# First pair of a fused MoE kernel: rows put together earlier, nine output pieces among its products, weights' low halves on VectorE, last group in halves

**Trace summary.** One profiled execution on the slowest core, in us unless ns is written; L12 is line 12 of the kernel. 1 busy time (PEld: TensorE's weight loads), 2 busy tenths in 40 slices (PEclk: granted clock), 3 DMA queues, 4 the chain that ended last, 5 costly groups with the idle time before them and its releaser, 6 DMA issues.

```text
span 607.1 us, 10788 instructions
## 1 busy us (share of the span) xinstructions
PE 598.5 (99%) x3709; PEld 496.1 (82%) x3709; DVE 464.9 (77%) x752; ACT 295.0 (49%) x585; POOL 309.2 (51%) x369
## 2 busy tenths in 40 slices
PE   8999999999899999999999999999999999999997
PEld 5999988887688888888888888888887888888886
DVE  7888563574878877877877877788887887877895
ACT  4654433134544445345345335335776566556540
POOL 5654320699743755455446446326776745544200
PEclk9999999999999999999999999999999999999999
DMA  8766330002301110210010110100101110010004
GB/s 325 270 239 201 132 133 2 3 2 71 112 1 52 53 53 22 83 53 28 26 53 26 28 52 27 53 26 2 36 18 53 52 53 26 28 28 0 1 0 157
DMA packets 18172, 39.16 MB, mean 65 GB/s; under 512 B 1984, under 2 KB 9792, under 8 KB 18112
## 3 DMA queue, kind: packets, MB, share of 16 engines
q1 hardware_dynamic: 18112, 38.40, 18.9%
HBM read 36.01 MB, written 2.38 MB: 63 GB/s over the span
## 4 chain that ended last, share of the span: by engine, by line
PE 96%; DVE 2%; ACT 1%; issue 1%; DMA 0%; DVEq 0%
PE bank L2005 40%; PE bank L1958 32%; PE bank L1724 8%; PE bank L1699 8%; PE bank L1977 2%; PE bank L1758 2%; PE bank L1802 1%; PE bank L1805 1%; PE bank L1792 1%; PE bank L1777 1%; ACT q_a_t L1125 0%; PE bank L1795 0%; DMA wu_sb<-wu_rows 0%; DVE bank L1578 0%; DVE w_pow L1304 0%
## 5 line engine op out<-in xcount | busy, mean ns | idle before, releaser
L2005 PE MATMUL bank<-w_lo,w_hi 128*128 128x512 f32 x729 | 185.9, 390 | 0.0
L1026 POOL TENSOR_TENSOR a_lo<-staging,a_hi 128x512 fp32r<-128x512 f32 (+3 forms) x96 | 98.4, 1036 | 148.2 <-ACT a_hi L1214 137.1
L2005 PEld LDWEIGHTS bank<-w_lo,w_hi 128*128 128x128 f32 x729 | 136.8, 188 | 28.6 <-DVE acc L1591 0.3
L1236 ACT ACTIVATE t_most<-bank 128x512 f32<-128x512 f32 x110 | 65.8, 598 | 58.4 <-PE bank L1958 56.2
L2005 PE MATMUL bank<-w_hi 128*128 128x512 f32 x351 | 91.8, 390 | 0.0
L1254 ACT ACTIVATE w_lo<-bank 128x512 fp32r<-128x512 f32 x81 | 48.0, 598 | 85.3 <-DVE bank L1609 53.9
L2005 PEld LDWEIGHTS bank<-w_hi 128*128 128x128 f32 x351 | 65.9, 188 | 13.7
L1591 DVE TENSOR_TENSOR acc<-bank,acc 128x512 f32<-128x512 f32 x86 | 58.6, 685 | 24.0 <-PE bank L2005 23.9
L1578 DVE SCALAR_TENSOR_TENSOR bank<-bank,t_most 128x512 f32<-128x512 f32 x92 | 63.9, 695 | 16.2 <-PE bank L1958 13.4
L1958 PE MATMUL bank<-x_hi,a_hi 128*128 128x512 f32 x171 | 67.0, 392 | 0.9 <-ACT t_most L1236 0.8
L1958 PE MATMUL bank<-x_hi,a_lo 128*128 128x512 f32 x171 | 66.7, 390 | 0.0
(11 more groups left out here) (179 smaller groups left out, 1155.6 us busy)
## 6 DMA issues: line engine op xcount, KB each, us to landing
staging<-weights SPq DMA_DIRECT2D x40, 384.0 KB, 3.6
rkv_in<-rkv_n SPq DMA_DIRECT2D x10, 640.0 KB, 5.4
rk_in<-rk_t SPq DMA_DIRECT2D x12, 512.0 KB, 5.3
staging<-weights SPq DMA_DIRECT2D x4, 768.0 KB, 8.9
out<-acc SPq DMA_DIRECT2D x9, 256.0 KB, 2.0
p_bc<-p_normalised SPq DMA_DIRECT2D x2, 768.0 KB, 4.8
staging<-p_normalised SPq DMA_DIRECT2D x2, 768.0 KB, 5.5
rkv_in<-rkv_n SPq DMA_DIRECT2D x2, 448.0 KB, 5.7
```

Source lines behind the costliest of these rows:

```text
L1026: pool.tensor_tensor(new, src, high.bitcast(F32), ALU.subtract).then_inc(sem["alo"], 1)
L1236: act.activation(t_tile(number), bank[:, bank_of(q, i), :], ACT.Copy, scale=float(sign)).then_inc(sem["copied"], 1)
L2005: last = pe.matmul(bank[:, at, :], v_parts[a][q % 2][:, f * DM + k * P:f * DM + (k + 1) * P], tiles[c][number % H_RING], start=(begins and ...
```

**Old kernel.**

| what | value |
|---|---|
| median time of 3 runs | 609.09 us (608.8 to 609.15) |
| the profiled execution's own time | 609.05 us |
| its span | 607.1 us |
| TensorE matmul busy | 598.5 us (99%), 3709 matmuls |
| VectorE busy | 464.9 us (77%) |
| ScalarE busy | 295.0 us (49%) |
| GpSimd busy | 309.2 us (51%) |
| share of TensorE in the chain that ended last | 96% |
| granted TensorE clock | 1.0 |

**Computes.**

```python
x = attention(r, k, v, w, u)               # decayed linear attention, 1536 tokens x 384
p = domain_probs / (domain_probs.sum(-1, keepdims=True) + 1e-09)
out = 0
for e in range(4):                         # four experts, F = 1024
    out += p[:, e:e+1] * (np.maximum(x @ w1[e], 0) @ w2[e])
h = out @ w_in                             # 384 -> 2048
return (h * sigmoid(1.702 * h)) @ w_out    # 2048 -> 384
```

**Patch.**

- `STEPS - KEPT_BACK`: the output pieces of steps 29 and 30, which stood ahead of the first product, now stand among the first pair's products as those of step 31 did: nine pieces instead of three (`OUTPUTS_AT`). Products 13 and 14 of the first pair change places (`FIRST_ORDER`, `done`).
- GpSimd puts together six row blocks (high plus low) as soon as their chunks are there; VectorE puts together the other three (`last_blocks`) after the last chunk. Before, GpSimd did four and VectorE five, from step 24 on. The high and low parts of the row sums come one or two steps earlier.
- The high parts of the first pair's weights are made by ScalarE at steps 28 and 29; the low parts by VectorE (`first_low`) at steps 29 and 30, no longer by GpSimd.
- The very last group is done in two halves of 256 columns in two banks, with an evacuation and a store each (`pieces_of`).

```diff
-OUTPUTS_AT, LASTS_AT = (0, 0, 1, 2, 3, 3), (33, 33.5, 34)
+KEPT_BACK = 3
+OUTPUTS_AT, LASTS_AT = (1, 2, 3, 4, 5, 6, 7, 8, 9), (56, 56.5, 57)
+FIRST_ORDER = (0, 1, 2, 3, 4, 5, 6, 7, 8, 9, 10, 11, 12, 14, 13)
-ROWS_HIGH = {JOIN + 1: (0,), JOIN + 2: (1, 2), JOIN + 3: (3,), JOIN + 4: (4, 5), JOIN + 5: (6, 7)}
-ROWS_LOW = {JOIN + 2: (0, 1), JOIN + 3: (2,), JOIN + 4: (3, 4), JOIN + 5: (5,), JOIN + 6: (6, 7)}
-FORM_BLOCKS = (1, 2, 2, 3, 5, 5, 5, 5, 5, 5, 5, 5, 5)
+ROWS_HIGH = {JOIN: (0,), JOIN + 1: (1, 2), JOIN + 2: (3, 4), JOIN + 3: (5, 6, 7)}
+ROWS_LOW = {JOIN + 1: (0,), JOIN + 2: (1, 2, 3), JOIN + 3: (4, 5), JOIN + 4: (6, 7)}
+FIRST_WEIGHTS = {STEPS - 4: (0, 1), STEPS - 3: (2, 3, 4)}
+FIRST_LOWS = {STEPS - 3: (0, 1), STEPS - 2: (2, 3, 4)}
+LEFT_AT = JOIN + 4
+EARLY_BLOCKS, LATE_BLOCKS = tuple((k, n) for n in range(BLOCKS - 1) for k in range(KT)), tuple((k, BLOCKS - 1) for k in range(KT))
+FORM_BLOCKS = (0, 1, 1, 1, 2, 2, 3, 3, 3, 3, 3, 3, 3)
...
 # WRITTEN["tensor"]
-        "o30.2 p0.0 o31.0 o31.1 p0.1 p0.2 p0.3 p0.4 p0.5 p0.6 p0.7 p0.8 o31.2 p0.9 p0.10 p0.11 p0.12 p0.13 p0.14 p1.0 "
-        "p1.1 g0.1.0 p1.2 p1.3 g0.1.1 p1.4 p1.5 g0.1.2 p1.6 p1.7 g0.2.0 p1.8 g0.2.1 p1.9 p1.10 g0.2.2 p1.11 g0.0.0 "
-        "p1.12 g0.0.1 p1.13 g0.0.2 p1.14",
+        "p0.1 o29.0 o29.1 p0.2 p0.3 p0.4 o29.2 o30.0 p0.5 o30.1 p0.6 o30.2 p0.7 p0.8 o31.0 o31.1 p0.9 o31.2 p0.10 "
+        "p0.11 p0.12 p0.14 p0.13 p1.0 p1.1 p1.2 g0.1.0 p1.3 p1.4 g0.1.1 p1.5 p1.6 g0.1.2 p1.7 p1.8 g0.2.0 p1.9 p1.10 "
+        "g0.2.1 p1.11 p1.12 g0.2.2 g0.0.0 p1.13 g0.0.1 p1.14 p2.0 g0.0.2",
...
 # WRITTEN["vector"]
-        "j0.8 z0.0 z0.1 z0.2 j0.10 j0.11 j0.12 m0.0 m0.1 m0.2 l0.0 j0.13 l0.1 l0.2 j0.14 j1.1 m0.3 m0.4 m0.5 j1.3 "
+        "j0.8 m0.1 z0.0 z0.1 z0.2 j0.10 j0.11 j0.12 m0.2 l0.0 j0.13 j0.14 m0.3 l0.1 l0.2 j1.1 l0.3 m0.4 e0.1.0 j1.3 "
...
+        def pieces_of(q, n, k):
+            at = KEPT[k] if kept(n, k) else shared_bank(q, n, k)
+            if (q, n, k) == (ALL_PAIRS - 1, *GROUPS[-1]):
+                return (at, slice(0, NB // 2)), (LEFT, slice(NB // 2, NB))
+            return ((at, slice(0, NB)),)
...
+        def done(q, i):
+            return PRODS[q] + (i if q else FIRST_ORDER.index(i)) + 1
...
-            for k, n in ((0, 1), (0, 0), (2, 0), (1, 0)):
-                pool.wait_ge(sem["xlo"], CH)
+            for k, n in EARLY_BLOCKS:
+                pool.wait_ge(sem["xlo"], (n + 1) * NB // P)
...
-            for piece in range(len(PIECES)):
-                weight_low(0, piece)
             second_low(0)
...
+            def last_blocks():
+                dve.wait_ge(sem["xlo"], CH)
+                for k, n in LATE_BLOCKS:
+                    cols = slice(n * NB, (n + 1) * NB)
+                    dve.tensor_tensor(blocks0[k, n], x_hi[:, k, cols].bitcast(F32), x_lo[:, k, cols].bitcast(F32),
+                                      ALU.add).then_inc(sem["blockv"], 1)
...
+            def first_low(piece):
+                dve.wait_ge(sem["ahi"], piece + 1)
+                first, last = PIECES[piece]
+                new, high = (x[:, 0, first * P:last * P].rearrange("p (i n) -> p i n", n=P) for x in (a_lo, a_hi))
+                src = plain_weight(0, first) if first >= SUMS else a_sum[:, first:last]
+                dve.tensor_tensor(new, src, high.bitcast(F32), ALU.subtract).then_inc(sem["alo"], 1)
...
-                    if j - 1 not in EARLY and j < STEPS - 1:
+                    if j - 1 not in EARLY and j <= STEPS - KEPT_BACK:
                         output(j - 1)
```

More of the change, by code:

```diff
@@ L110 @@
 )
-BARE = {"take": (3, 9, 15, 18, 24, 30), "join": (6, 12, 21, 27, 33, 36, 39, 44, 52), "gate": (24, 30, 36.5, 48, 56, 61),
-        "high": (25, 31, 38, 49, 57, 62), "low": (34, 35, 41, 52.5, 60, 65), "leave": ()}
+BARE = {"take": (4, 16, 28, 34, 46, 58), "join": (12, 24, 42, 54, 63, 66, 69, 72, 75), "gate": (45, 57, 66, 72, 75, 78),
+        "high": (46, 58, 67, 73, 76, 79), "low": (49, 61, 70, 76, 79, 82), "leave": ()}
 SUMS_AT = tuple(2 + 3 * i for i in range(SUM_STEPS))
-OUTPUTS_AT, LASTS_AT = (0, 0, 1, 2, 3, 3), (33, 33.5, 34)
+KEPT_BACK = 3
+OUTPUTS_AT, LASTS_AT = (1, 2, 3, 4, 5, 6, 7, 8, 9), (56, 56.5, 57)
 PIECES_AT = (10, 20, 32, 41, 44)
 SECOND_AT = 55
+FIRST_ORDER = (0, 1, 2, 3, 4, 5, 6, 7, 8, 9, 10, 11, 12, 14, 13)
 PIECES = ((0, 4), (4, 8), (8, 12), (12, 14), (14, 15))
@@ L622, in pairs @@
             order = []
-            for i in range(PRODUCTS):
-                order += [("output", STEPS - 2 + n // KT, n % KT) for n, at in enumerate(OUTPUTS_AT) if at == i]
+            for place, i in enumerate(FIRST_ORDER):
+                order += [("output", STEPS - KEPT_BACK + n // KT, n % KT) for n, at in enumerate(OUTPUTS_AT) if at == place]
                 order.append(("product", 0, i))
@@ L844, in _ @@
             for n, k in GROUPS:
-                sp.wait_ge(sem["evac"], LEAVES[ALL_PAIRS - 1, n, k] + 1)
-                sp.dma_start(out[k * P:(k + 1) * P, n * NB:(n + 1) * NB], blocks1[k, n]).then_inc(s_store, 16)
-            sp.wait_ge(s_store, 16 * BLOCKS * KT)
+                for i, (_, cols) in enumerate(pieces_of(ALL_PAIRS - 1, n, k)):
+                    sp.wait_ge(sem["evac"], LEAVES[ALL_PAIRS - 1, n, k] + i + 1)
+                    sp.dma_start(out[k * P:(k + 1) * P, n * NB:(n + 1) * NB][:, cols], blocks1[k, n][:, cols]).then_inc(s_store, 16)
+            sp.wait_ge(s_store, 16 * (BLOCKS * KT + 1))
         @block.gpsimd
@@ L974, in form @@
                 else:
-                    pool.wait_ge(sem["block"], 4)
-                    pool.wait_ge(sem["blockv"], FORM_BLOCKS[i])
+                    pool.wait_ge(sem["block"], len(EARLY_BLOCKS))
+                    if FORM_BLOCKS[i]:
+                        pool.wait_ge(sem["blockv"], FORM_BLOCKS[i])
                 if i == 0:
@@ L1228, in take @@
                 number = t_number(q, o)
-                act.wait_ge(sem["prod"], PRODS[q] + i + 1)
+                act.wait_ge(sem["prod"], done(q, i))
                 if number >= T_RING:
@@ L1233, in take @@
                         act.wait_ge(sem["l2"], STEPS)
-                elif t_tile(number) is t_of[number]:
+                elif number in (2, 5):
                     act.wait_ge(sem["l2"], STEPS - 2)
@@ L1272, in _ @@
                     sum_high(0, blocks0, i)
[L1273 to L1277, removed]
+                for piece in FIRST_WEIGHTS.get(j, ()):
+                    weight_high(0, piece)
             second_high(0)
@@ L1363, in evacuate @@
                 else:
-                    dve.wait_ge(sem["l2k"], KT + tiles[-1])
+                    dve.wait_ge(sem["l2k"], (KT - 1) * (KEPT_BACK - 1) + 1 + tiles[-1])
                 dve.wait_ge(s_prob[0], 16)
@@ L1377, in step @@
                                          ALU.max, ALU.subtract).then_inc(sem["hlo"], 1)
-                if j == JOIN + 1:
+                if j == LEFT_AT:
                     evacuate(JOIN // FT - 1)
+            def last_blocks():
[4 more added lines that the diff above has]
+                                      ALU.add).then_inc(sem["blockv"], 1)
             wide = dve.value_load(flag[0:1, 0:1], min_val=0, max_val=1)
@@ L1456, in _ @@
                         x_low(i, y_bank(i))
+                        if i == CH - 1:
+                            last_blocks()
                     elif what == "diagonal" and i < CH:
@@ L1557, in join @@
                 before = [x for x in ADDED if x < i and PRODUCT[x][5] == o]
-                dve.wait_ge(sem["prod"], PRODS[q] + i + 1)
+                dve.wait_ge(sem["prod"], done(q, i))
                 if before:
@@ L1595, in leave @@
                     dve.wait_ge(sem["evac"], LEAVES[q - 1, n, k] + 1)
-                    dve.tensor_tensor(blocks1[k, n], src, acc2[n, k], ALU.add).then_inc(sem["evac"], 1)
+                    for i, (home, half) in enumerate(pieces_of(q, n, k)):
+                        dve.wait_ge(sem["grp"], groups(q, n, k) + i)
+                        dve.tensor_tensor(blocks1[k, n][:, half], bank[:, home, half], acc2[n, k][:, half], ALU.add).then_inc(sem["evac"], 1)
                 else:
@@ L1620, in tile_low @@
                                   ALU.subtract).then_inc(sem["tlo"], 1)
[L1622 to L1627, removed]
-            for j in range(JOIN, STEPS):
[L1630 to L1634, removed]
+            def first_low(piece):
[4 more added lines that the diff above has]
+                dve.tensor_tensor(new, src, high.bitcast(F32), ALU.subtract).then_inc(sem["alo"], 1)
+            for j in range(JOIN, STEPS):
                 step(j)
-                if j == JOIN:
-                    put_together(((2, 1), (2, 2), (1, 2)))
                 for i in ROWS_LOW.get(j, ()):
                     sum_low(0, blocks0, i)
+                for piece in FIRST_LOWS.get(j, ()):
+                    first_low(piece)
             for what, q, *rest in order_of("vector", "join", "leave", "gate", "low", "rest", "rows", "last"):
@@ L2000, in group @@
```

(11 more changed lines are left out.)

**Forecast.** The prediction took TensorE to bound the kernel, with matmuls following without a gap almost everywhere. From 609.1 us it took 2.4 us (first-pair gaps) and 0.3 us (end): 606.4 us, 8 times in 10 between 605.3 and 608.0 us.

**After the run.** Faster: a run takes 0.5% less time than it did.

| what | before | after |
|---|---|---|
| median time, 6 runs each | 609.06 us (608.6 to 609.15) | 606.03 us (605.2 to 606.59) |
| span of the profiled execution | 607.1 us | 604.2 us |
| TensorE matmul busy | 598.5 us (99%) | 597.1 us (99%) |
| GpSimd busy | 309.2 us (51%) | 304.7 us (50%) |

The ratio of after to before is 0.995, with a 95% interval of 0.9938 to 0.9963: 3.03 us faster.

What follows compares the result with a forecast made beforehand.

Steps and rivals of the forecast that it cites:

- gaps in the first pair: From the first pair's first product to the first group: gaps fall from about 4.5 to about 2.1 us, gaining 2.4 us.
- 0.3 us at the end: Last group in halves: slower matmuls, but a shorter last evacuation and a last store carrying half; gain 0.3 us.
- nearly none up to product 10: First pair: six more output pieces, 4.1 us of work, among the products leave nearly no gaps up to product 10.
- row sums 9 us earlier: Before the first pair: row sums begin some 9 us earlier, so weights and rows should be ready for products about 4 us earlier.
- the way to 610.5 us: Strongest way to a slower time: row or weight low parts 3 to 5 us late, gaps return; slower had chance 0.05.
- the first group's wait: First group needs VectorE's third low part, behind about 13 VectorE operations, more than eight products take: a gap of 0.6 us.
- Product 14: In the first pair, product 14 waits for VectorE's join of product 11: a gap of 0.3 us.
- smaller delays: Gaps elsewhere, beside the separately named waits: 0.3 us of the about 2.1 us expected to remain.
- The second pair's product 1: It follows product 0 in the same bank, so TensorE idles for ScalarE's 0.60 us copy and signals: 0.9 us.
- The change adds no TensorE work there: Between the first pair's first product and the first group, the change was said to add no TensorE work.
- The last twelve matmuls: Last group's twelve matmuls, half-width at 0.12 us each, take 1.44 instead of 1.36 us.
- the last evacuation: At the kernel's end, VectorE's last evacuation shrinks from 0.69 to about 0.4 us.

**Why the prediction was right, and which of its steps missed.**

- **What was forecast and what came.** The first pair is the stage of 15 products between expert 0 and the first groups. The prediction was 606.4 us (605.3 to 608.0), as 2.4 us from gaps in the first pair and 0.3 us at the end. Measured were 606.03 us against 609.06 us.
- **The main cause holds.** TensorE stood 4.5 us in all between the first pair's first product and the first group, because a product's bank had to be read first and there was little else to do; nine output pieces instead of three are that something else. In the traces the gaps fell from 4.48 to 1.68 us, with none left up to product 12 (the forecast: nearly none up to product 10). That is 2.80 us, beside 2.9 us by which the whole span shrank. With six of the pieces put back ahead of the products, and everything else of the change kept, the gaps were 4.29 us and the kernel took 608.18 us. Of the difference of 0.6 us that is then left to the kernel before, which took 608.79 us in the same rounds, no part was run by itself.
- **The earlier rows are a condition, not a gain.** The prediction said that row sums 9 us earlier would have rows and weights ready for products that start 4 us earlier, and named the failure of this as the way to 610.5 us. With rows and weights' parts made as before and the pieces left among the products, the kernel took 611.61 us: two waits of 1.6 and 2.1 us for GpSimd's low parts, and behind them a stretch of 4 us in which TensorE's granted clock was 0.57, which cost some 1.7 us. That last part the prediction had not priced.
- **The step that missed: the first group's wait.** The first group of six matmuls was said to need VectorE's third low part and so to stand 0.6 us. There was no such gap. A group's first three matmuls read the first low part and only the other three the third one, which ended at 162.17 us in the trace after, 0.5 us before those three started (162.66 us, three starts of 0.227 us behind 161.98). The trace of before said so already: there the third low part ended at 163.87 us, after the first group's start at 163.74. This term should have been zero.
- **The other gaps had the right size.** Product 14, which waits until VectorE has added product 11's result, stood 0.41 us (forecast 0.3); smaller delays came to 0.3 us (forecast 0.3). The second pair's product 1, which follows product 0 in the same bank, stood 0.94 us (forecast 0.9), and for the reason given: ScalarE's copy of the bank ended at 160.38 us and the product started at 160.52, the same 0.14 us behind the copy as in the kernel before (162.66 and 162.80). The profile names a GpSimd low part of the second pair's weights that ended at 160.51 us; that is the fourth piece, while this product reads the third, done at about 159.8 us. By these times a faster copy could have gained up to some 0.6 us; it was not tried.
- **Missed altogether: a cost before the first pair.** "The change adds no TensorE work there" was right, but GpSimd's six row blocks at 83 us made four VectorE operations of 1.00 us in all take 4.69 us, and the stretch around them became 0.39 us longer. With the same blocks 14 us later they took 1.01 us, the stretch had its old length, and the kernel took 605.09 us. The Trainium skill, page "SBUF — State Buffer", section "SBUF: two separate sides", says that VectorE and GpSimd share one pair of SBUF ports under an exclusive lock: of a VectorE operation with two SBUF inputs and a GpSimd operation that reads SBUF, the one that starts first has the pair for its whole instruction, and the other waits. The trace agrees: the slowed operations read SBUF alone (`part`, `w_pow`, `late_kv`; and `q_r_mid` from `rk_in` and `w_pow`, 1.77 us against 0.69), while `h_lo`, with one input in PSUM, kept its 0.68 us. Not every such operation was slowed: `q_k_mid`, from `rk_in` and `q_tab_k`, took 0.72 us against 0.68 between them.
- **The end was worth more than the forecast.** The last twelve matmuls took 1.43 us (16.40 us for 78, less 66 at 0.2268), as forecast (1.44), and the last evacuation 0.42 us (forecast 0.4). The forecast gave the smaller last store almost nothing; from the last evacuation's end to the span's end 2.15 us passed instead of 2.46. In all 0.58 us less from the last evacuation's start, 0.5 us net with the slower matmuls, against 0.3.
- **Errors that cancelled, by luck.** In the first pair 2.8 us were won where 2.4 were forecast, and 0.2 us more at the end; the stretch before the first pair cost 0.5 us that was not in the sum. So the total came out within 0.4 us of the forecast though three of its terms were off.
- **Which engine makes the low parts does not matter.** With only the low parts back on GpSimd it took 605.97 us: they were done at 139.7 us, before the first product at 142.2 us.

**What to carry to other kernels.**

Where one stage hands over to the next and banks turn around slower than TensorE works, keep independent matmuls of the old stage back and spread them among the new stage's: the same work in another order gave 2 us here. Then look at what must now be ready sooner, since a rearrangement without its inputs cost more (5.6 us) than it could give (2.8 us). And before moving work into an engine's idle time, look at what its neighbour on the same memory ports does in those microseconds: a wait of 14 us more cost nothing and took a slowed chain away.

**What the runs showed of the hardware.**

- Four VectorE operations of 96 elements a partition took 4.69 us beside GpSimd's 128x512 additions (8.04 us for six) and 1.00 us without them. In the kernel with the later blocks, GpSimd's six additions from 96.6 us took 7.54 us; beside them VectorE's `q_a_t` copies, which read PSUM, took 1.36 us for two, as against 1.34 us for the same two in the kernel before with GpSimd idle.
- After two TensorE waits of 1.6 and 2.1 us, with only three matmuls between them, the granted clock was 0.57 from 146 to 150 us and starts lay 0.43 us apart; from 150 us on it was 1.00 again. The waits in the first pair of the other kernels, at most 1.1 us each (158.34 to 159.70 us in the kernel before, less 0.23), left it at 1.0.
- Behind a wait at a granted clock of 1.0 the first matmul took 0.47 us instead of 0.39, and the next one started 0.31 us later instead of 0.23 (157.33 and 160.52 us in the kernel after).
- A wait that the profile puts down to one engine can end with another: in the kernel after, TensorE's wait until 160.52 us is labelled with GpSimd, whose piece for that product was done at about 159.8 us, while ScalarE's copy of the bank ended at 160.38.
